# Delta rule in 32-token chunks: the state kept in PSUM, the inverse multiplied into keys and values ahead of the chain

## What was changed

A step of 64 tokens becomes two chunks of 32, and a partition block of 32 rows holds one batch and one half of a step. The blocks are merged from 16 to 32 rows only; `z32` and `o12` and their copies go. The inverse is multiplied into the keys (`turned_x_keys`, copied to `TKT`) and into the values (`x_values`, which starts the sum in PSUM) ahead of the chain; `read_state` adds the state's part to the same PSUM sum, with `norm_e` negated so that the signs fit. The state stays in two PSUM banks, to which `add_state` adds, and ScalarE copies it to SBUF for the next chunk. VectorE no longer takes part in the chain. Loads come in pieces of 32 tokens, those of the values are issued by GpSimd, and router and convolution take the new token order. The diff, cut to its core:

```diff
...
-            def r_step(n):
-                g, st = divmod(n, GS)
-                if st == 0:
-                    dve.wait_ge(s_vh, g + 1)
-                dve.wait_ge(s_ks, n + 1)
-                dve.tensor_tensor(heads(r_sb[:]), two(0), heads(v_nat[:, g % NV, st * H:(st + 1) * H]),
-                                  ALU.subtract).then_inc(s_r, 1)
-
-            def s_step(n):
-                dve.wait_ge(s_sp, n + 1)
-                dve.tensor_tensor(su[:, 1 - n % 2].rearrange("p m b d -> p b m d"), two(0),
-                                  su[:, n % 2].rearrange("p m b d -> p b m d"), ALU.add).then_inc(s_st, 1)
...
                 o.then_inc(s_xp, 1)
-                for u in range(U):
-                    for b in range(B):
-                        i = 2 * b
-                        o = pe.matmul(blocks(5)[quad[i], u], Dm[quad[i], g % GR * U + u], IZ[quad[i], u],
-                                      start=True, stop=True)
-                o.then_inc(s_xtp, 1)
-
-            def z32(g):
-                pe.wait_ge(s_xtc, g + 1)
-                pe.wait_ge(s_x0, g + 1)
-                for u in range(U):
-                    for b in range(B):
-                        o = pe.matmul(blocks(6)[quad[2 * b + 1], u], M[quad[2 * b], g % NM, u, BLK:STEP], XT[quad[2 * b], u],
-                                      start=True, stop=True)
-                o.then_inc(s_z32, 1)
-
-            def o12(g):
-                pe.wait_ge(s_z32c, g + 1)
-                pe.wait_ge(s_x1, g + 1)
-                for u in range(U):
-                    for b in range(B):
-                        o = pe.matmul(blocks(5)[quad[2 * b], u], Z32[quad[2 * b + 1], u],
-                                      X64[quad[2 * b + 1], g % 2, u, 1], start=True, stop=True)
-                o.then_inc(s_o12, 1)
-
...
+        def load(eng, src, dst, s, g):
+            for i in range(NBLK):
+                h, b = divmod(i, B)
+                for st in range(GS):
+                    t0 = (g * GS + st) * STEP + h * BLK
+                    eng.dma_start(dst[quad[i], st * H:(st + 1) * H, :],
+                                  src[b, :, t0:t0 + BLK, :].rearrange("h t d -> t h d")).then_inc(s, 16)
+
+        LOADED = 16 * NLOAD * GS
...
+            def load_v(g):
+                load(pool, v, v_nat[:, g], s_lv[g], g)
...
+            load_v(0)
             weights(0)
             weights(1)
+            load_v(1)
+            pool.wait_ge(s_sub, NSUB)
+            weighted_values(0)
             weighted_keys(0)
-            weighted_values(0)
...
+            def tkt_copy(n):
+                act.wait_ge(s_tp, SUB * (n + 1))
+                act.copy(TKT[:, n % 2].rearrange("p b s m t -> p b (s m t)"),
+                         ps[:, BK:BK + B, 0:SUB * NP * BLK]).then_inc(s_tc, 1)
+
+            def w_copy(j):
+                n, h = divmod(j, SUB)
+                if j:
+                    act.wait_ge(s_wp, j)
+                else:
+                    act.wait_ge(s_xv, 1)
+                act.copy(w_sb[half[h], n % 2].rearrange("p (m r) d -> p r m d", r=R),
+                         ps[half[h], BW:BW + R, 0:HW].rearrange("p r (m d) -> p r m d", m=NP)).then_inc(s_w, 1)
+
+            def s_copy(j):
+                act.wait_ge(s_sp, j + 1)
+                act.copy(su[:, (j + 1) % NS].rearrange("p b m d -> p b (m d)"),
+                         ps[:, BS:BS + B, 0:HW]).then_inc(s_st, 1)
+
+            def out_copy(j):
+                n, h = divmod(j, SUB)
+                act.wait_ge(s_op, j + 1)
+                act.copy(x_all[half[h], n].rearrange("p (m r d) -> p r m d", r=R, d=D),
+                         ps[half[h], BW:BW + R, 0:HW].rearrange("p r (m d) -> p r m d", m=NP)).then_inc(s_x, 1)
+
+            def router_x(m, i):
                 act.wait_ge(s_rt, m + 1)
...
+            def gram(g):
+                i = pair(g)
+                return ps[:, i:i + 2, :].rearrange("p r (q c t) -> p c r q t", c=2, t=BLK)
+
+            def mask_k(g):
+                dve.wait_ge(s_gr, GS * (g + 1))
+                dve.wait_ge(s_wt, g + 1)
+                dve.tensor_tensor(heads(M[:, g // GR, g % GR * U:(g % GR + 1) * U]), gram(g)[:, 0],
+                                  heads(weight[:, g % 2]), ALU.mult).then_inc(s_gM, 1)
+
+            def mask_q(g):
+                dve.tensor_tensor(heads(KQ[:, g]), gram(g)[:, 1], heads(weight[:, g % 2]), ALU.mult).then_inc(s_gK, 1)
...
+                dve.scalar_tensor_tensor(out=IZ[:, g % 2], in0=blocks(BK), scalar=late_row[:, 0:1],
+                                         in1=eye32[:].unsqueeze(1).to_broadcast([P, U, BLK]), op0=ALU.mult,
+                                         op1=ALU.add).then_inc(s_iz, 1)
...
             norms_b(1)
-            mask(0)
-            mask(1)
-            fold(0)
-            mask(2)
-            mask(3)
-            fold(1)
+            mask_k(0)
+            mask_k(1)
             to_units(0)
             substitute(NSUB)
             from_units(0)
+            mask_q(0)
+            one_plus(0)
             norms_a(2)
+            mask_q(1)
             norms_b(2)
-            one_plus(0)
-            mask(4)
-            mask(5)
-            fold(2)
             norms_a(3)
+            mask_k(2)
...
             def products(n):
...
-                                          kq[row[r], n, :, m, tok[b]], start=True, stop=True)
+                        for i in range(NBLK):
+                            c0 = (st * NP + m) * 2 * BLK
+                            o = pe.matmul(bank[pair(g) + r][quad[i], c0:c0 + 2 * BLK], kq[row[r], n % NR, 0, m, quad[i]],
+                                          kq[row[r], n % NR, :, m, quad[i]], start=True, stop=True)
...
+            def turned_x_keys(n, h):
+                g, st = divmod(n, GS)
+                pe.wait_ge(s_xc, g + 1)
+                if h:
+                    pe.wait_ge(s_tp, SUB * n + h)
                 for m in range(NP):
                     for r in range(R):
                         for b in range(B):
+                            u, i, c0 = st * H + 2 * m + r, h * B + b, (h * NP + m) * BLK
+                            o = pe.matmul(bank[BK + b][row[r], c0:c0 + BLK], k_nat[quad[i], g, u, 0:D],
+                                          X[quad[i], g % 2, u], start=True, stop=True)
+                o.then_inc(s_tp, 1)
+
+            def x_values(j):
+                n, h = divmod(j, SUB)
                 g, st = divmod(n, GS)
+                pe.wait_ge(s_xc, g + 1)
+                pe.wait_ge(s_vh, g + 1)
+                if j >= SUB:
+                    pe.wait_ge(s_x, j - SUB + 1)
                 for m in range(NP):
                     for r in range(R):
                         for b in range(B):
+                            u, i = st * H + 2 * m + r, h * B + b
+                            o = pe.matmul(bank[BW + r][quad[i], m * D:(m + 1) * D], X[quad[i], g % 2, u],
+                                          v_nat[quad[i], g, u], start=(m == 0), stop=(j == 0), skip_group_check=True)
+                o.then_inc(s_xv, 1)
+
+            def read_state(j):
+                n, h = divmod(j, SUB)
+                pe.wait_ge(s_tc, n + 1)
+                pe.wait_ge(s_st, j)
                 for m in range(NP):
                     for r in range(R):
                         for b in range(B):
+                            o = pe.matmul(bank[BW + r][quad[h * B + b], m * D:(m + 1) * D], TKT[row[r], n % 2, b, h, m],
+                                          su[row[r], j % NS, b, m], start=False, stop=True, skip_group_check=True)
+                o.then_inc(s_wp, 1)
+
+            def add_state(j):
+                n, h = divmod(j, SUB)
                 g, st = divmod(n, GS)
+                pe.wait_ge(s_kb, g + 1)
+                pe.wait_ge(s_w, j + 1)
                 for m in range(NP):
                     for r in range(R):
                         for b in range(B):
+                            i = h * B + b
+                            o = pe.matmul(bank[BS + b][row[r], m * D:(m + 1) * D], kb[quad[i], g % NKB, st * H + 2 * m + r],
+                                          w_sb[quad[i], n % 2, 2 * m + r], start=(j == 0 and m == 0), stop=True,
+                                          skip_group_check=True)
+                o.then_inc(s_sp, 1)
+
+            def out(j):
+                n, h = divmod(j, SUB)
+                g, st = divmod(n, GS)
+                pe.wait_ge(s_w, j + 1)
+                if j:
+                    for m in range(NP):
+                        for r in range(R):
+                            for b in range(B):
+                                i = h * B + b
+                                pe.matmul(bank[BW + r][quad[i], m * D:(m + 1) * D], kq[row[r], n % NR, 1, m, quad[i]],
+                                          su[row[r], j % NS, b, m], start=(m == 0), stop=False, skip_group_check=True)
+                pe.wait_ge(s_gK, g + 1)
+                for m in range(NP):
```

(187 more changed lines are left out.)

501 lines of the change are left out of this document (172 added, 329 removed).

## What the kernel has to compute

```python
k_n = k / (norm(k) + 1e-6)
for t in range(768):                       # per batch and head
    y[t]  = q[t] @ state                   # state before this token
    v_old = state^T k_n[t]
    state = state + beta[t] * outer(k_n[t], v[t] - v_old)
x = y as (2, 768, 384)
e[s] = argmax(x[s] @ w_gate), or e[s-1] if sigmoid(x[s] @ w_local) >= 0.5
out1[s] = p[e] * (relu(x[s] @ w1[e]) @ w2[e])
h = relu(out1 @ w_in); c = conv of 3 taps over tokens (h); out = (h * sigmoid(c)) @ w_out
```

## Baseline

| | us |
|---|---|
| median of 3 runs (lowest, highest) | 618.04 (615.24, 623.77) |
| span of the profiled execution, first to last instruction | 613.7 |
| TensorE matmul busy / VectorE / ScalarE / GpSimd in it | 503.6 / 369.3 / 286.3 / 97.9 |
| loop over the 12 steps in it, with the router's last logits | 59.7 to 240 |

### Its profile

How to read it: one execution, slowest core, us unless ns; L and a number is a source line. 1 busy time by engine, 2 the same in 40 slices (tenths; PEclk the granted TensorE clock), 3 DMA queues, 4 the chain that set the end, 5 groups by cost and what they waited for, 6 DMA issues and landing times.

```text
span 613.7 us, 16957 instructions
## 1 busy us (share of the span) xinstructions
PE 503.6 (82%) x7052; PEld 461.3 (75%) x7052; DVE 369.3 (60%) x540; ACT 286.3 (47%) x463; POOL 97.9 (16%) x132
## 2 busy tenths in 40 slices
PE   6728789798979897202999999999998796799997
PEld 5628678687868786102889989899897585799997
DVE  4593356424460112741799999999993437777671
ACT  4304223131313223322799999999983134343532
POOL 4322231030500000282011010110100600000000
PEclk9776565557557675555999999999999699799999
DMA  7744510101000002355376555674100410000202
GB/s 130 132 79 99 202 30 3 22 10 29 4 3 4 4 3 74 138 200 190 119 257 241 197 180 181 227 245 140 51 17 23 133 36 0 0 1 2 77 1 79
DMA packets 60835, 54.66 MB, mean 89 GB/s; under 512 B 41156, under 2 KB 54340, under 8 KB 60775
## 3 DMA queue, kind: packets, MB, share of 16 engines
q1 hardware_dynamic: 55750, 41.37, 22.7%
q0 software_dynamic: 3968, 12.19, 5.9%
q10 hardware_dynamic: 1056, 0.20, 0.2%
HBM read 76.16 MB, written 12.19 MB: 144 GB/s over the span
## 4 chain that ended last, share of the span: by engine, by line
PE 45%; DVE 3%; ACT 2%; issue 2%; DMA 1%; POOL 0%; DVEq 0%; POOLq 0%
PE ps L1423 4%; PE ps L1425 4%; PE ps L1424 4%; PE ps L1440 4%; PE ps L1442 4%; PE ps L1441 4%; PE ps L1704 3%; PE ps L1702 3%; PE ps L1703 3%; PE ps L1689 3%; PE ps L1691 2%; PE ps L1690 2%; PE ps L1432 2%; PE ps L1413 1%; DVE cv L1629 1%
## 5 line engine op out<-in xcount | busy, mean ns | idle before, releaser
L1381 DVE TENSOR_TENSOR w2l<-raw,w2h 128x768 fp32r<-128x768 f32 x76 | 67.8, 952 | 6.9 <-ACT w2h L1324 6.8
L1381 DVE TENSOR_TENSOR w1l<-raw,w1h 128x1024 fp32r<-128x1024 f32 x54 | 62.9, 1219 | 3.3 <-ACT w1h L1324 1.2
L1324 ACT CAST w2h<-raw 128x768 fp32r<-128x768 f32 x76 | 58.3, 852 | 1.2 <-DMA raw<-in_moe_w_dram 1.2
L1440 PE MATMUL ps<-w2h,hh 128*128 128x384 f32 x152 | 52.3, 344 | 1.8 <-DVE hl L1386 1.8
L1324 ACT CAST w1h<-raw 128x1024 fp32r<-128x1024 f32 x54 | 53.4, 1069 | 0.7 <-DMA raw<-in_moe_w_dram 0.7
L1442 PE MATMUL ps<-w2h,hl 128*128 128x384 f32 x152 | 50.9, 335 | 0.0
L1441 PE MATMUL ps<-w2l,hh 128*128 128x384 f32 x152 | 50.8, 334 | 0.0
L1423 PE MATMUL ps<-w1h,xh 128*128 128x512 f32 x114 | 47.6, 417 | 1.6 <-DVE xl L1373 1.6
L1425 PE MATMUL ps<-w1h,xl 128*128 128x512 f32 x114 | 45.8, 401 | 0.0
L1424 PE MATMUL ps<-w1l,xh 128*128 128x512 f32 x114 | 45.3, 397 | 0.0
L1689 PE MATMUL ps<-mh,wih 128*128 128x384 f32 x96 | 33.8, 352 | 10.3 <-ACT h L1560 10.3
(11 more groups left out here) (215 smaller groups left out, 1187.8 us busy)
## 6 DMA issues: line engine op xcount, KB each, us to landing
raw<-in_moe_w_dram SPq DMA_DIRECT2D x57, 512.0 KB
raw<-in_moe_w_dram SPq DMA_DIRECT2D x76, 384.0 KB
x_sorted<-zeros SPq DMA_DIRECT2D x1, 3648.0 KB, 13.2
x_all<-x_sorted POOLq DMA_DIRECT2D x19, 192.0 KB, 2.8
y_sorted<-x_all POOLq DMA_DIRECT2D x19, 192.0 KB, 2.2
q_nat<-in_q_dram SPq DMA_DIRECT2D x24, 96.0 KB, 3.1
v_nat<-in_v_dram SPq DMA_DIRECT2D x24, 96.0 KB, 3.0
out_dram<-res SPq DMA_DIRECT2D x12, 192.0 KB, 2.0
```

Of the source, the lines that this page charges most:

```text
L1324: act.copy(hi(par), raw).then_inc(s_wh, 1)
L1381: dve.tensor_tensor(lo(par), raw, hi(par).bitcast(F32), ALU.subtract).then_inc(s_wl, 1)
L1440: pe.matmul(psY[par], hh[:, i, c], w2h[:, par, f], start=(f == 0), stop=False)
```

## Measured

Change in run time: +4.6%.

| | before | after |
|---|---|---|
| median us (runs) | 619.52 (4) | 648.06 (4) |
| lowest, highest | 615.24, 623.77 | 647.87, 652.09 |
| ratio, 95% interval | | 1.0463 [1.0387, 1.0539] |
| span of the profiled execution | 613.7 | 646.5 |

The account below looks back on a forecast made before the run. The prediction took TensorE's work per step, near half clock, to bound the kernel ahead of token routing. From 618 us, +24 for twelve steps, +1 router and -6 front gave 637 us, 8 in 10 between 604 and 660.

Parts of the forecast that it names:

- TensorE bounds the stage: Ahead of token routing, TensorE's work per step decides, more than the shorter chain through the copies; busy 154.8 of 180.3 us.
- What goes is worth 4.3 us a step: Removed per step: the 64-row product with the inverse, 1.9 us, and transposed merge with two 32-row products, about 2.4.
- Two diagonal 32-row tiles, 42 ns a record at 48 columns: Values times inverse and output from the values: 42 ns a record estimated, 128 records, 5.4 us per step.
- Half the columns make a record on four tiles cost 25 ns: Four-tile matmul records cost 27 to 31 ns; 25 expected with half the columns; state read and output, 3.1 us per step.
- A step of 17 us: Each of the twelve steps takes 17 us with small gaps, where it took 15.0: +24 us.
- the rest of the work: Per step in the twelve steps: products, turns and router 3.3 us; remaining blocks 1.5.
- The front gives back 6 us: Before the first state read, second merge, folds and query masks go: -8 us; more and smaller loads cost 2.
- The router's small matmuls cost 1 us: The router's extra small matmuls add 1 us to the kernel.
- The other side that was named: In the steps, small tiles overlap and work hides every copy: step 13.5 us, kernel 597; faster by over 2%: 0.26.

## Review

### Why the prediction was right in direction and range, and 11 us short

The forecast was 637 us within 604 to 660, slower by over 2% most likely; measured were 648.06, 4.6% above before. **The main cause: in the twelve steps TensorE's lines take 227.7 us where they took 166.1, because a chunk of 32 tokens needs as many matmul records as one of 64 did, a record gets shorter by a quarter at most at the same clock, and the inverse is multiplied into keys and values where it was multiplied once into their difference (57.7 us instead of 22.1).** The stage grew from 181.3 to 223.1 us. The lower granted clock is 11 to 17 us of that, by estimate.

- *TensorE bounds the stage, the chain of copies does not.* Right after the change: it is busy 207.1 of 223.1 us. Before, it held less: in the seventh step, at half clock, TensorE waited 3.5 of 14.3 us for VectorE. With every copy of the chain made twice, 22.4 us more of copies in its links, the kernel took 3.7 us more. With three quarters of the product of inverse and values left out from the third chunk on (21.4 us of TensorE's lines), which is no link of the chain, it took 15.8 us less.
- *What goes is worth 4.3 us a step (1.9 for the product with the inverse, 2.4 for the second merge).* The product measured 1.8 (22.1 us / 12). With the merge from 32 to 64 rows left out of the kernel before for all but one of 16 heads, it took 585.11 us instead of 620.66, at a clock that varied between runs; of the 27.7 us by which the profiled execution's span fell, 22.0 lie in the steps (1.8 a step) and 4.5 ahead of them. The changed kernel takes 60 us more than this one: that is what the rest of the change costs.
- *Two diagonal 32-row tiles, 42 ns a record at 48 columns.* They took 47 (36.1 us / 768 and 35.9 / 768). With 72.0 us these two products, inverse times values and the output from the values, are the largest part of the stage: each step pays 6.0 us instead of 5.4.
- *Half the columns make a record on four tiles cost 25 ns instead of 27 to 31.* The state read and the output from the state took 27 to 28 (20.3 us / 736, 20.2 / 736), keys times inverse 28 (21.6 / 768) where I put 23, the state update 29 (21.6 / 736) where I put 28.
- *A step of 17 us.* This is the step of the sum that failed: measured 18.6 (223.1 / 12). The term most off is the rest of the work, products, transposes, router and the merge to 32 rows: it was put at 4.8 us a step and took 6.0 (72.0 us / 12). The same work took 5.3 a step even before (63.5 us / 12), and the change moved the transposes of two more steps into the stage (4.3 us in all). Each price was also read off rows at a mean clock of 0.59, and the changed stage ran at 0.50 throughout.
- *No term of the sum stood for the clock, though it was said to be near half.* Adding the same eight full-width matmuls to each step of both kernels showed its price: before, the stage's clock rose from 0.58 to 0.79 and 35.3 us of added matmuls cost nothing by the medians (621.02 us against 620.51); after, it rose from 0.50 to 0.56 and they cost 25.1 us. From that, from the lines of the kernel before priced at half clock (181 us instead of 166.1), and from one kind of step that the kernel before ran at half clock in 14.3 us and again at full clock in 9.1, 11 to 17 us of the stage's 41.8 are the lower clock. The Trainium skill, "TensorE: Matmul & The Clock Gate", Part 1, says that the default state is throttled and activity releases the throttle; that added matmuls raised the clock agrees with it. After the change the granted clock was 0.50 throughout, with TensorE busy 207.1 of 223.1 us.
- *The front gives back 6 us.* Near: 7.5 in the profiled execution, 6 in those of the three variants of the changed kernel, whose steps start at 53.6 to 53.8 us. The earlier inverse (42.1 us instead of 45.9) makes half of the 7.5; in the other half the second merge goes, and so do the transposes that now come later.
- *The router's small matmuls cost 1 us.* Not seen: all behind the steps is 1.5 us shorter.

The other side that was named, a step of 13.5 us with small tiles that overlap like the four-tile block products at 13 to 16 ns a record, did not come (its 597 us should have read 595 by its own terms): those products feed four diagonal tiles in turn, while the two largest products have only two in each half of a step. The Trainium skill, "TensorEngine Tiling (Array Packing)", Key Properties, says that different tiles can load and multiply in parallel. The trace agrees in sum: after the change, 32-row records of 32 columns take 17 ns on four tiles in turn (11.0 us / 640), and before it they took 28 on two (9.0 us / 326); at 48 columns they took 47 on two.

What stays open: why the granted clock stayed at 0.50 in the steps after the change where it rose at times before. Tile size and the pauses differ between the kernels, and neither was tried alone. With the 64-row product of the inverse issued twice, the clock of the stage before read 0.61 instead of 0.58, so this added work did not lower it.

### What to carry to other kernels

Where TensorE is full between the links of a chain, the length of a link hardly matters (22.4 us more of copies cost 3.7 us), and halving the chunk doubles the records of every product that is issued per chunk. Count records and the tiles they alternate over, and price each from a row with the same number of tiles. Let the range hold the price at half clock too: here the rows had 0.59 and the stage ran at 0.50. Not tried here: issuing the halves of a step so that all four 32-row diagonals take turns.

### What the runs showed of the hardware

- Full-width matmuls of zeros, 35.3 us of them over twelve steps, made no difference to the time of the kernel before (ratio 0.9971 [0.9923, 1.0019]): the granted clock of the stage rose from 0.58 to 0.79, and its other lines took 136 us instead of 166.1.
- The same program gets a different mean clock from run to run, and its time mostly follows: the kernel before took 613.83 us at 0.804 and 623.19 at 0.778 on one chip. That is not all of it: on another chip it took 617.89 and 623.82 us, both at 0.792. The changed kernel, at half clock through the steps of its profiled execution, took 647.87 to 648.10 us in three runs of four and 652.09 in the fourth (0.751).
- At half clock, 32 records of the state read on four tiles took 1.10 us with 64 columns of weights and 0.87 with 32: half the columns saved a fifth. The output from the values, on two tiles, took 1.95 us with 64 x 64 weights and 1.49 with 32 x 32.
